# The scores' eviction ahead of the rectified distances on ScalarE, in a top-32 attention with two expert layers

**Profiler page.** How to read it: one execution, slowest core, us unless ns; L and a number is a source line. 1 busy time by engine, 2 the same in 40 slices (tenths; PEclk the granted TensorE clock), 3 DMA queues, 4 the chain that set the end, 5 groups by cost and what they waited for, 6 DMA issues and landing times.

```text
span 1188.1 us, 24734 instructions
## 1 busy us (share of the span) xinstructions
PE 1057.5 (89%) x9522; PEld 894.3 (75%) x9523; DVE 799.8 (67%) x1649; ACT 544.5 (46%) x929; POOL 438.1 (37%) x555
## 2 busy tenths in 40 slices
PE   4368998988988989989979999993799999999996
PEld 2257997977877978879968999993677777777774
DVE  5789999988989999999999999303422121221211
ACT  2376666566567676676676666520011111111110
POOL 0135555445445455546465445530212111121111
PEclk8598999989999989989999999995799999999998
DMA  6830000210011040000000000008432623420110
GB/s 138 261 77 2 1 9 3 47 34 22 15 28 28 2 95 1 15 8 1 9 15 2 15 2 2 15 15 304 179 109 98 243 100 131 165 91 35 34 35 4
DMA packets 81744, 70.95 MB, mean 60 GB/s; under 512 B 61991, under 2 KB 61991, under 8 KB 81642
## 3 DMA queue, kind: packets, MB, share of 16 engines
q1 hardware_dynamic: 77586, 58.26, 15.7%
q0 software_dynamic: 4000, 11.28, 2.8%
q10 hardware_dynamic: 56, 0.02, 0.0%
HBM read 60.08 MB, written 11.27 MB: 60 GB/s over the span
## 4 chain that ended last, share of the span: by engine, by line
PE 74%; DVE 6%; issue 5%; ACT 4%; POOL 4%; SPq 4%; DMA 1%; ACTq 0%; POOLq 0%; DVEq 0%
PE PM L1115 17%; PE SIX L1220 13%; PE PM L1227 10%; PE PM L1112 10%; PE SIX L1067 6%; PE SIX L1038 5%; PE SIX L1053 5%; DVE TOP L848 2%; PE SIX L1227 2%; DVE BIG L857 2%; PE PM L1130 1%; POOL P L526 1%; SPq L443 1%; POOL XM L553 1%; POOL DX L543 1%
## 5 line engine op out<-in xcount | busy, mean ns | idle before, releaser
L848 DVE MAX8 TOP<-BIG 128x8 f32<-128x576 f32 x576 | 405.6, 743 | 39.7 <-ACT BIG L661 39.6
L857 DVE MATCH_REPLACE8 BIG<-TOP,BIG 128x576 f32<-128x576 f32 x432 | 316.5, 738 | 0.0
L526 POOL TENSOR_TENSOR P<-BIG,P 128x576 f32<-128x576 f32 x144 | 202.7, 1430 | 149.3 <-ACT P L650 149.0
L1115 PE MATMUL PM<-XM,WMIX 128*128 128x128 f32 (+3 forms) x1728 | 226.7, 288 | 13.5 <-POOL XM L553 7.1
L1115 PEld LDWEIGHTS PM<-XM,WMIX 128*128 128x128 f32 x1728 | 214.7, 196 | 17.7 <-issue 5.9
L987 DVE TENSOR_SCALAR WMIX<-SIX 128x512 f32<-128x512 f32 x22 | 15.2, 691 | 237.6 <-PE SIX L1220 237.6
L1112 PE MATMUL PM<-KSQ,WMIX 128*128 128x128 f32 (+3 forms) x1152 | 146.6, 283 | 0.5 <-ACT X1T L731 0.3
L1112 PEld LDWEIGHTS PM<-KSQ,WMIX 128*128 128x128 f32 x1152 | 139.4, 193 | 2.2 <-ACT X1T L731 0.5
L1227 PE MATMUL PM<-BIG,WMIX 128*128 x288 | 126.6, 592 | 0.0
L1067 PE MATMUL SIX<-BIG 128*64 128x65 f32 x2880 | 105.9, 231 | 13.1 <-ACT BIG L667 13.1
L650 ACT ACTIVATE P<-BIG,NB 128x576 f32<-128x576 f32 x144 | 103.2, 765 | 25.4 <-DVE NB L834 25.3
(11 more groups left out here) (126 smaller groups left out, 1107.1 us busy)
## 6 DMA issues: line engine op xcount, KB each, us to landing
BIG<-in_moe_w SPq DMA_DIRECT2D x16, 2048.0 KB, 13.3
x_rows<-XROW SPq DMA_DIRECT2D x24, 192.0 KB, 2.0
BIG<-in_k SPq DMA_DIRECT2D x32, 128.0 KB, 2.5
BIG<-in_q SPq DMA_DIRECT2D x32, 128.0 KB, 2.5
BIG<-in_v SPq DMA_DIRECT2D x32, 128.0 KB, 2.4
WMIX<-in_moe_w_k SPq DMA_DIRECT2D x1, 2048.0 KB, 8.8
WMIX<-in_moe_w_v SPq DMA_DIRECT2D x1, 2048.0 KB, 15.5
WMIX<-in_moe_w_r SPq DMA_DIRECT2D x1, 1024.0 KB, 10.9
```

What stands on the lines that cost most here:

```text
L526: nc.gpsimd.tensor_tensor(P[n % 2][:, t, :], SC[n % 3][:, t, :], P[n % 2][:, t, :], ALU.subtract).then_inc(sub_done, 1)
L848: nc.vector.max(TOP[:, n % 2, t, 8 * r:8 * r + 8], src[:, t, :]).then_inc(top, 1)
L857: nc.vector.match_replace(WK[:, t, :], TOP[:, n % 2, t, 8 * r:8 * r + 8], src[:, t, :], NEG).then_inc(top, 1)
L1115: last = nc.tensor.matmul(o, (wk if kind == "k" else wr)[:, c, f * 128:(f + 1) * 128], XM[:, at % 2, "kr".index(kind), c, 0:n], start=(c = ...
```

**Timings so far.**

- time, median of 3 runs: 1191.22 us (1189.13 to 1194.34)
- the profiled execution: time, span: 1190.01 us, 1188.1 us
- busy over the span: TensorE 89%, VectorE 67%, ScalarE 46%, GpSimd 37%
- busy from 100 to 200 us: TensorE 98.50, VectorE 100.00, ScalarE 66.61, GpSimd 53.22 us
- busy from 200 to 300 us: TensorE 86.05, VectorE 92.61, ScalarE 64.51, GpSimd 48.79 us
- busy from 300 to 400 us: TensorE 92.10, VectorE 94.39, ScalarE 66.34, GpSimd 50.23 us
- busy from 400 to 500 us: TensorE 92.68, VectorE 99.58, ScalarE 66.67, GpSimd 49.15 us
- busy from 500 to 600 us: TensorE 94.88, VectorE 98.13, ScalarE 68.89, GpSimd 51.90 us
- busy from 600 to 700 us: TensorE 94.92, VectorE 98.86, ScalarE 66.12, GpSimd 51.18 us
- first and last eviction of scores: 11.3 us, 737.7 us after the start of the span

**Computes.**

```python
# attention: batch 4, heads 8, rows 576, head size 64
scores = scale * np.matmul(q, k.transpose(0, 1, 3, 2))
kth = np.partition(scores, -top_k, axis=-1)[..., -top_k:-top_k + 1]    # top_k = 32
scores = np.where(scores >= kth, scores, -1000000000.0)
attn = np.exp(scores - np.max(scores, axis=-1, keepdims=True))
attn = attn / (np.sum(attn, axis=-1, keepdims=True) + 1e-09)
x = np.matmul(attn, v)
# gated layer (mixes each row with the row before it)
k = np.maximum(xk @ w_k, 0.0)
v = k * k @ w_v
x = 1.0 / (1.0 + np.exp(-(xr @ w_r))) * v
# experts, one per token
h = np.maximum(x[b, s] @ w1[e], 0.0)
out[b, s] = p[e] * (h @ w2[e])
```

**Change tried.** ScalarE's order inside a slot: the evictions at place C and the scores of step k + 1 now come before the rectified distances of step k - 1. The same instructions are issued, the semaphores and their counts are the same, and the other engines' programs are untouched.

```diff
             for k in range(NSLOTS):
-                if 0 < k <= NSTEPS:
-                    relu(k - 1)
                 job_evicts(k, "C")
                 if k + 1 < NSTEPS:
                     scores_out(k + 1)
+                if 0 < k <= NSTEPS:
+                    relu(k - 1)
                 if 0 <= k - 2 < NSTEPS:
                     turned_out(k - 2)
                 job_evicts(k, "A1")
```

**Effect.** The edit cost 2.2% of the run time.

The changed kernel takes 1212.76 us (1210.93 to 1219.06), the kernel before 1190.18 us beside it: a ratio of 1.0215, with a 95% interval of 1.0181 to 1.025 (the two medians divided give 1.019). It is slower by 22.6 us, where 1186 us had been forecast.

What follows compares the result with a forecast made beforehand. The prediction took VectorE as the busiest engine in the attention steps, with TensorE close behind, and its wait for scores as the possible gain. 1191.2 - 6 + 1 gave about 1186 us, range 1174 to 1198 us.

Steps and rivals of the forecast that it cites:

- VectorE's wait for the scores: Attention steps, 100 to 820 us: 14.1 us in 8 waits, at most 11.4 us recoverable; 6 us counted as gain.
- the 27 slots in which ScalarE waits for scores: Distances now run behind these waits (43.8 us in all), delaying transposes' eviction and product with V up to 1.43 us; charged 1 us.
- The strongest way to the other side: Product with V and jobs behind it stall for a third of 27 x 1.43 us, 13 us on full TensorE; near 1204 us.
- the distances, the subtraction and the exponential have most of a slot in hand: In the attention steps, making the distances later was taken to leave these three most of a slot to spare; no cost charged.

**Why the prediction was wrong.**

The main cause: in 21 of the 72 slots that make distances, ScalarE's two distances (1.43 us), which used to run while it waited for TensorE's scores, now run behind that wait and hold up the eviction of a finished job whose PSUM bank TensorE needs for a job shortly after. With the order changed in those 21 slots alone the kernel took 1210.48 us, against 1186.09 us before; the whole change took 1212.76 us. The traces show how: TensorE's idle time in the 19 of these slots that lie in the steady part went from 29.3 to 42.2 us, and 10.5 of these 12.8 us stand in front of jobs that wait for ScalarE's evictions. Much of the rest is longer busy time on TensorE with the same matmuls, at a lower granted clock, whose cause is open.

- **That VectorE's wait for the scores is what can be given back** (14.1 us, of which 6 us were counted). This step failed. In 10.4 of the 14.1 us the eviction had itself waited for TensorE, so only 3.6 us stood behind ScalarE's order. And VectorE was the busiest engine, but it didn't set the pace in most of the changed kernel: with one small product per step made shorter, 16.6 us of VectorE's work went away and the time moved only from 1212.76 to 1211.29 us. TensorE's order is fixed, and 42 of 66 steps took it the same time within 0.05 us before and after. Scores that leave earlier can't shorten such a step. Single waits did shrink, one from 1.38 to 0.74 us, but the sum grew from 14.1 to 23.4 us, and 22.0 of these follow an eviction that had waited for TensorE.
- **That the 27 slots in which ScalarE waits for scores cost 1 us, because TensorE has jobs to run between the transposes and the product with V.** This is the term that was mis-sized, and by the most. The price per slot, up to 1.43 us, was right. But only the wait at the product with V was looked at, and that one hardly moved (2.7 to 4.6 us). The jobs themselves wait for ScalarE: behind the transposes come the evictions of finished jobs, and where two or more jobs end in place A (between the transposes and the product with V) the next one needs the bank of the first. In one such slot (two jobs that turn rows, then one that makes logits) that wait went from 0.83 to 2.05 us; in the 19 slots the jobs' waits for ScalarE's evictions grew from 28.4 to 38.9 us, by 10.5 us where 1 us had been charged.
- **What stood nowhere in the sum: TensorE's clock.** In the same slot the 32 matmuls behind the product with V took 5.27 instead of 3.77 us at a mean granted clock of 0.70 instead of 1.00, and the slot lost 2.82 us with a wait that was 1.22 us longer. Over the attention steps TensorE's idle time grew by 14.9 us and its busy time by 9.0 us, with the same matmuls. The mean granted clock of whole runs was 0.936 to 0.945 in 11 runs of the kernel before and 0.925 to 0.935 in the four with the order changed in the 21 slots alone. So the clock seems to have a part in the loss; but that a longer wait lowers it in a given slot isn't shown, for with the old order and VectorE's shorter product the same slot ran at 0.86 behind a wait of 0.79 us and took 12.28 us in place of 10.72 us.
- **The strongest way to the other side** named the product with V and the jobs behind it, 13 us and 1204 us. The direction and the price per slot were right; it lacked the jobs ahead of the product, and the clock. That its 13 us come near the 12.8 us of longer waits is luck, since it sought them in other waits: those for the transposes grew by 1.9 us.
- **That the distances, the subtraction and the exponential have most of a slot in hand** was too much. ScalarE's exponentials waited 0.6 us in all for the subtraction before, and 11.7 us, in 24 waits, after the change. With the order changed in the other slots alone they waited 11.6 us, and the kernel took 1193.53 us, 7.4 us over the 1186.09 us of before; that the one makes the other isn't shown. Further back nothing is in hand: with the distances put behind the transposes and the eviction of the slot's first finished job, these waits were 89.6 us and the kernel took 1263.7 us.

Left open: what makes the 7.4 us of the other slots (the profiled execution of that kernel, 1189.5 us long, doesn't show them), why the two parts of the change, 24.4 and 7.4 us, make more than the 22.6 us of the whole, and why single slots became shorter (one of 12.84 us took 10.07 us with the full change). How the loss divides between longer waits and the lower clock is only read from the traces, and what lowers the clock isn't known; no run held the clock fixed.

**What to carry to other kernels.**

Before an instruction moves behind a wait in an engine's queue, go down that queue and ask of every entry it will now hold up who waits for it, above all evictions that free a PSUM bank, and not only for the next product in the plan. Work that runs inside another wait can be free, and the same work behind the wait can be paid almost in full where the queue is needed soon after: here 1.43 us of work made one wait 1.22 us longer. Before a wait is counted as gain, see whether what ended it had itself been waiting. A fixed program compares well step by step: mark one instruction per step on the engine with the fullest fixed order, subtract, and the steps that differ show where to look. Sum idle and busy time apart, over several executions: here the idle time followed the order, and the busy time also moved between executions of one order.

**What the hardware showed that was not expected.**

VectorE's product of 128x4 elements, with both operands in SBUF, normally took 0.14 us and in the changed kernel up to 1.24 us when a GpSimd instruction, mostly the subtraction, was running; it ended with the GpSimd instruction, within 0.04 us. The same product with one SBUF operand never took over 0.17 us in either order (0.166 and 0.169 us), beside the same subtractions. The Trainium skill, "SBUF — State Buffer", section "SBUF: two separate sides", says that VectorE and GpSimd share a port pair by an exclusive lock, and that an instruction of VectorE with two SBUF inputs contends with a GpSimd instruction that reads SBUF; this trace agrees, by 0.14 against up to 1.24 us. Here the collisions cost 6 us of VectorE's time before and 17 us after (busy time less that of the one-operand form, 16.5 - 10.6 and 27.2 - 10.6), and next to none of it on the path in the changed order; in the old order the one-operand form was worth 0.3%.

TensorE's clock fell while the engine was busy. Stretches of 1 us after the change (stretch, length, busy us and instructions of TensorE, weight load, VectorE, ScalarE and GpSimd, then granted TensorE clock, DMA share, GB/s), behind the wait of 2.05 us that ended at 304.99 us; another, of 3.41 us, had ended at 297.40 us:

```profile
306.00:307.00 1.00, 1.00 (x25) 0.98 (x25) 1.00 (x3) 0.82 (x3) 0.00 (x0) 1.00 0.49 152
307.00:308.00 1.00, 1.00 (x31) 0.88 (x25) 1.00 (x4) 0.04 (x1) 0.00 (x0) 0.81 0.62 184
308.00:309.00 1.00, 1.00 (x5) 1.00 (x6) 1.00 (x2) 0.23 (x1) 0.00 (x0) 0.50 0.07 16
309.00:310.00 1.00, 1.00 (x7) 1.00 (x6) 1.00 (x5) 0.00 (x0) 0.00 (x0) 0.50 0.00 0
310.00:311.00 1.00, 1.00 (x7) 1.00 (x6) 1.00 (x2) 0.00 (x0) 0.00 (x0) 0.50 0.00 0
311.00:312.00 1.00, 1.00 (x10) 1.00 (x10) 0.96 (x2) 0.00 (x0) 0.00 (x0) 0.98 0.00 0
```

The granted clock is at 0.50, the level of 1.2 GHz, for over three of these stretches, although TensorE was busy in every one, and then back at 2.4 GHz. Before the change the waits at the same two places were 3.42 and 0.83 us, and the clock of the same matmuls stayed at 1.00. But in the old order with VectorE's shorter product these waits were 3.42 and 0.79 us, and the mean granted clock of the slot in which these matmuls lie (296.73 to 309.01 us there) was 0.86 all the same. In the kernel with the order changed in the other slots alone one wait of 1.56 us, up to 601.10 us, lay between these two stretches, in both of which TensorE was busy throughout:

```profile
580.00:599.50 19.50, 19.50 (x223) 17.70 (x217) 19.50 (x44) 14.24 (x22) 10.03 (x9) 1.00 0.01 2
602.00:610.00 8.00, 8.00 (x65) 6.69 (x65) 8.00 (x19) 3.08 (x7) 0.00 (x0) 0.50 0.15 46
```

Before the change the same wait at that place was 1.56 us as well, and the 8 us behind it (600.60 to 608.60 us) ran at 1.00. So the length of the wait doesn't tell whether the clock falls, and one execution's clock says little about another's.
